# ScalarE instead of GpSimd waits for the scatter-add to land, and the gate columns are loaded after a later gather

**Profiler page.** How to read it: one execution, slowest core, us unless ns; L and a number is a source line. 1 busy time by engine, 2 the same in 40 slices (tenths; PEclk the granted TensorE clock), 3 DMA queues, 4 the chain that set the end, 5 groups by cost and what they waited for, 6 DMA issues and landing times. The chain is left out here.

```text
span 1220.3 us, 30559 instructions
## 1 busy us (share of the span) xinstructions
PE 1106.0 (91%) x7823; PEld 879.6 (72%) x7824; DVE 864.4 (71%) x2059; ACT 281.8 (23%) x549; POOL 370.7 (30%) x535
## 2 busy tenths in 40 slices
PE   6889888899998999889989988997999999999997
PEld 4777666677876777767767876875477888877775
DVE  3777668679787878778778785886766535666862
ACT  3665211221212121221211211212001212212111
POOL 1024323233232333333333242342213222323231
PEclk8997989899999999999999998998999999999999
DMA  8999645557566656567466665665257646777962
GB/s 314 366 364 378 205 157 161 158 173 189 172 175 170 174 172 182 164 179 183 138 181 181 172 178 145 177 180 106 39 169 244 220 138 197 218 246 219 299 210 99
DMA packets 117144, 237.73 MB, mean 195 GB/s; under 512 B 19683, under 2 KB 60819, under 8 KB 116986
## 3 DMA queue, kind: packets, MB, share of 16 engines
q1 hardware_dynamic: 36266, 104.43, 26.7%
q10 hardware_dynamic: 64304, 90.34, 23.5%
q0 software_dynamic: 16544, 42.61, 14.8%
HBM read 161.36 MB, written 76.75 MB: 195 GB/s over the span
## 5 line engine op out<-in xcount | busy, mean ns | idle before, releaser
L1611 PE MATMUL moe_ps_y<-weights,moe_h_hi 128*128 (+1 forms) x616 | 260.9, 424 | 24.1 <-issue 16.5
L1611 PE MATMUL moe_ps_h<-weights,moe_x_hi 128*128 (+1 forms) x640 | 254.8, 398 | 17.3 <-ACT moe_x_hi L1682 8.5
L1612 PE MATMUL moe_ps_y<-weights,moe_h_hi 128*128 (+1 forms) x616 | 251.7, 409 | 0.0
L1612 PE MATMUL moe_ps_h<-weights,moe_x_hi 128*128 (+1 forms) x640 | 250.3, 391 | 0.0
L1451 DVE SCALAR_TENSOR_TENSOR moe_bank<-moe_weighed,cols_wide 128x512 f32<-128x512 f32 x306 | 202.0, 715 | 11.8 <-POOL moe_y L1585 11.8
L1740 DVE SCALAR_TENSOR_TENSOR moe_h_lo<-moe_h_moved,moe_h_hi 128x256 fp32r<-128x256 f32 x308 | 110.0, 419 | 112.1 <-ACT moe_h_hi L1691 112.0
L1616 PE MATMUL moe_ps_h<-weights,moe_x_lo 128*128 (+1 forms) x640 | 171.4, 390 | 0.0
L149 DVE TENSOR_TENSOR weights<-stage,weights (+1 forms) x128 | 156.7, 1226 | 19.5 <-DVE weights L143 19.5
L1611 PEld LDWEIGHTS moe_ps_y<-weights,moe_h_hi 128*128 128x128 f32 x616 | 123.2, 200 | 55.8 <-issue 30.7
L1611 PEld LDWEIGHTS moe_ps_h<-weights,moe_x_hi 128*128 128x128 f32 x640 | 120.9, 189 | 53.1 <-issue 28.7
L1616 PE MATMUL moe_ps_y<-weights,moe_h_lo 128*128 (+1 forms) x616 | 152.2, 389 | 0.0
(11 more groups left out here) (277 smaller groups left out, 1076.4 us busy)
## 6 DMA issues: line engine op xcount, KB each, us to landing
stage<-in_w SPq DMA_DIRECT2D x128, 512.0 KB, 4.4
h_d<-moe_h_turned ACTq DMA_DIRECT2D x80, 512.0 KB, 3.2
moe_h_moved<-h_d ACTq DMA_DIRECT2D x320, 128.0 KB, 4.2
v_sb<-in_v SPq DMA_DIRECT2D x24, 520.0 KB, 5.7
k_sb<-in_k SPq DMA_DIRECT2D x24, 368.0 KB, 6.1
x_d<-zero SPq DMA_DIRECT2D x27, 260.0 KB, 6.1
q_sb<-in_q SPq DMA_DIRECT2D x24, 256.0 KB, 4.6
x_d<-x_sb ACTq DMA_DIRECT2D x24, 256.0 KB, 5.9
```

Of the source, the lines that this page charges most:

```text
L1611: pe.matmul(out, a_hi, b_hi, start=(i == 0), stop=False)
L1612: pe.matmul(out, a_hi, b_lo, start=False, stop=False)
```

**Timings so far.**

| what | value |
|---|---|
| median of 3 runs | 1217.91 us (1213.72 to 1223.01) |
| the profiled execution, own time | 1222.03 us |
| its span | 1220.3 us |
| granted TensorE clock, mean | 0.963 |
| TensorE matmul busy | 1106.0 us, 91% |
| VectorE busy | 864.4 us, 71% |
| ScalarE busy | 281.8 us, 23% |
| GpSimd busy | 370.7 us, 30% |
| DMA | 237.73 MB, mean 195 GB/s |

**Computes.**

```python
# attention: q, k, v of (4, 8, 768, 64), chunks of 32 queries see 16 keys left, 8 right and 8 memory keys
x = attention(q, k, v, mem_k, mem_v)              # (3072, 512)
# stage one: top 2 of 8 experts
noisy = x @ w_gate + log1p(exp(x @ w_noise)) * noise
top2, top2_w = top_2(noisy), softmax_of_top_2(noisy)
for e in range(8):
    for k in range(2):
        mask = top2[:, k] == e
        out[mask] += top2_w[mask, k, None] * (relu(x[mask] @ w1[e]) @ w2[e])   # w1 (512, 1024), w2 (1024, 512)
# stage two: the best of 8 experts by out @ w_gate2
out2[mask] = prob[mask, None] * (relu(out[mask] @ w1_2[e]) @ w2_2[e])
```

**Change tried.** GpSimd's `free_row`, which waited for the scatter of tile t to land and then raised `y_free`, is gone. ScalarE's `hand_over` waits on the count of landed scatters itself. ScalarE's loop for stage one is a new one, `add_scalar_loop`: the hand-over of tile u stands behind the park of tile u+3, where the old loop had it at the end of its turn, behind the fetch and ahead of the activation of the next transposed tile. In `add_rows` GpSimd waits for the hand-over ahead of its copy of the row numbers, not behind it. SyncE waits for three gathers of the main buffer ahead of `load_cols`, and so ahead of `load_rest` too. The dot products of the last tile no longer wait for `y_free`; the last `weigh` waits for the scatter.

```diff
--- before.py
+++ after.py
@@ -518,6 +518,7 @@
             sp.wait_ge(s("gathered"), 16)
             x.load_first(sp, NSTAGE - 1)
             sp.wait_ge(sem("place_done"), 3)
+            sp.wait_ge(s("gathered"), EARLY * 16)
             x.load_cols(sp, gate_d)
             x.load_rest(sp)
 
@@ -528,7 +529,6 @@
 
         @block.gpsimd
         def _(pool):
-            pool.sem_inc(s("y_free"), 1)
             pool.sem_inc(z.s("y_free"), 1)
             pool.sem_inc(s("tailed"), 1)
             make_constants(pool, c, sem)
@@ -586,7 +586,6 @@
             x.keep_gate(pool, EARLY + 1)
             x.gather(pool, EARLY + 2)
             x.add_rows(pool, 0)
-            x.free_row(pool, 0)
             x.add_loop(pool, 1, m)
             pool.sem_inc(sem("x2_whole"), 1)
 
@@ -907,11 +906,10 @@
             x.high_h(act, 1, end=True)
             x.weigh(act, 0)
             x.fetch(act, 2)
-            x.hand_over(act, 0)
             x.high_x(act, 3)
             act.wait_ge(sem("tabled"), 1)
-            m = x.tiles(act)
-            x.scalar_loop(act, 2, m)
+            m = x.tiles_but_two(act)
+            x.add_scalar_loop(act, 1, m)
 
             for j in range(NSTAGE):
                 act.wait_ge(sem(f"stage_in{j}"), (E + 1) * (16 * NCHUNK // NSTAGE) + 16)
@@ -1442,9 +1440,7 @@
         if isinstance(t, int) and t == 0:
             dve.wait_ge(self.sem("cols_in"), 32)
             dve.wait_ge(self.sem("y_tail"), 2)
-        elif last:
-            dve.wait_ge(s("y_free"), t)
-        elif lo == 0 and not end:
+        elif lo == 0 and not end and not last:
             dve.wait_ge(s("tailed"), t + 1)
         for e in range(lo, hi):
             dve.wait_ge(s("dotted"), t * LOGITS + (2 * LOGITS + e - 2))
@@ -1570,6 +1566,9 @@
 
         s = self.s
         y, to_row = self.xg_b if end else self.y, self.to_row_end if end else self.to_row
+        if not end and not last:
+            pool.wait_ge(s("handed"), t + 2)
+            pool.nop(nofuse=True)
         row = self.row_of(pool, t, self.routes.early_out, self.routes.out)
         pool.tensor_copy(to_row[:, :], row).then_inc(s("to_row"), 1)
 
@@ -1577,8 +1576,6 @@
         if end or last:
             pool.wait_ge(s("scattered"), t * 16)
             pool.wait_ge(s("y_ready"), t + 2)
-        else:
-            pool.wait_ge(s("handed"), t + 2)
         pool.wait_ge(s("dotted"), self.dots_done(t))
         if not end and not last:
             pool.nop(nofuse=True)
@@ -1588,11 +1585,6 @@
         at = bass.IndirectOffsetOnAxis(ap=to_row[:, 0:1].bitcast(U32), axis=0)
         pool.indirect_dma_start(self.y_rows, at, y[:, :], None, bounds_check=NPAD - 1,
                                 oob_is_err=True, compute_op=ALU.add).then_inc(s("scattered"), 16)
-
-    def free_row(self, pool, t):
-
-        pool.wait_ge(self.s("scattered"), t * 16 + 16)
-        pool.sem_inc(self.s("y_free"), 1)
 
     def x_transposes(self, pe, t, second=False):
         xg = self.xg_b if second else self.xg
@@ -1696,7 +1688,9 @@
         s = self.s
         act.wait_ge(s("l2_done"), t + 2)
         to = self.xg_b if end else self.weighed if self.add and not last else self.y
-        if last or not self.add and not end:
+        if self.add and last:
+            act.wait_ge(s("scattered"), (t - 1) * 16)
+        elif not self.add and not end:
             act.wait_ge(s("y_free"), t if last else t + 1)
         elif not end and not (isinstance(t, int) and t == 0):
             act.wait_ge(s("dotted"), t * LOGITS + 2 * LOGITS)
@@ -1711,7 +1705,8 @@
 
         s = self.s
         act.wait_ge(s("y_ready"), t + 2)
-        act.wait_ge(s("y_free"), t + 1)
+        if not (isinstance(t, int) and t == 0):
+            act.wait_ge(s("scattered"), t * 16)
         act.nop(nofuse=True)
         act.copy(self.y[:, 0:DM], self.weighed[:, :]).then_inc(s("handed"), 1)
 
@@ -1816,20 +1811,37 @@
         self.splits(dve, frm, mid)
         self.low_h(dve, m + 1)
 
+    def add_scalar_loop(self, act, begin, m):
+
+        def tile(u, end=False):
+            self.high_x(act, u + 4)
+            self.park(act, u + 3)
+            self.hand_over(act, u)
+            self.high_h(act, u + 2, end=end)
+            self.weigh(act, u + 1)
+            self.fetch(act, u + 3)
+
+        tile(begin - 1)
+        with act.Fori(begin, m) as u:
+            tile(u)
+        tile(m, end=True)
+        self.hand_over(act, m + 1)
+        self.high_h(act, m + 3, last=m + 2)
+        self.weigh(act, m + 2, end=True)
+        self.weigh(act, m + 3, last=True)
+
     def scalar_loop(self, act, begin, m):
 
         def tile(t, end=False):
             self.high_x(act, t + 2)
             self.park(act, t + 1)
             self.high_h(act, t, end=end)
-            if end and not self.add:
+            if end:
                 self.fetch(act, t + 1)
                 self.weigh(act, t - 1)
             else:
                 self.weigh(act, t - 1)
                 self.fetch(act, t + 1)
-            if self.add:
-                self.hand_over(act, t - 1)
 
         with act.Fori(begin, m) as t:
             tile(t)
@@ -1855,11 +1867,8 @@
             self.keep_gate(pool, t + (EARLY + 1))
             self.gather(pool, t + (EARLY + 2))
             self.add_rows(pool, t)
-            self.free_row(pool, t)
         self.add_rows(pool, m)
-        self.free_row(pool, m)
         self.add_rows(pool, m + 1)
-        self.free_row(pool, m + 1)
         self.add_rows(pool, m + 2, end=True)
         self.add_rows(pool, m + 3, last=True)
         pool.wait_ge(s("gathered"), m * 16 + 64)
```

**Predicted.** TensorE was taken to bound stage one, delayed by late gathers: 1.55 us a tile, about 77 us in all. Two thirds of that, 1 us a tile over 50 tiles, is 50 us, so 1168 us, range 1145 to 1198.

**After the run.** Run time went down by 7.1%.

The kernel after takes 1135.13 us (median of 4 runs, 1130.09 to 1137.67), the kernel before 1220.46 us beside it. The ratio is 0.9288, with a 95% interval of 0.9212 to 0.9365: 85 us less. The predicted 1168 us and the lower end of its range, 1145 us, both lie above the measured time.

The account below looks back on a forecast made before the run.

Parts of the forecast that it names:

- the ring: GpSimd in stage one: scatter, wait for its landing, gate and gather, next scatter; 12.06 us against TensorE's 11.38 us.
- two thirds, 1 us a tile: Stage one: share of the 1.55 us a tile loss expected back, 50 us over 50 tiles.
- The discount: Stage one: not all 77 us expected, for VectorE's 10.4 us of work a tile and tiles with more weight splits.
- helps a little: ScalarE in stage one: the park now goes ahead of its wait for the scatter's landing; no size given.
- perhaps 3 us: Later column load: keeps traffic off one early gather, about 3 us of a 6.0 us wait; may hold VectorE's first dot products.
- The strongest way to be slower: Scatter lands after the park, ScalarE delays the h activation, second product waits 0.5 us in 50 tiles: 1243 us; slower 0.03.

**Why the prediction had the direction right and the size wrong.**

**The main cause.** GpSimd no longer stands still between its scatter and the next gather until the scatter has landed. With that wait alone put back the kernel took 1196.6 us instead of 1135.1 us, its transposes waited 35.0 us for gathers instead of 4.9, and a tile took 12.64 us instead of 11.30. With the wait back beside ScalarE's old order it cost 74 us (1212.8 against 1138.5 us). This part of the reasoning, a ring of scatter, landing, gather, next scatter that takes 12.06 us against TensorE's 11.38 us, was right: with the wait back a turn of the ring measured 12.27 us, and in the kernel after TensorE was busy for all of 200 to 700 us. The 12.06 us is one of the ring's shorter turns, though. GpSimd's scatters in the kernel before, 165 to 830 us (duration in ns, first and last start in us):

```profile
L1589 POOL DMA_INDIRECT x_d<-moe_y,moe_to_row x49: 1603/1616/2565, 193.5 to 821.9; - x49
```

They came 628.4 / 48 = 13.09 us apart. So the ring by itself is some 0.7 us a tile too long, about 34 us of 50 tiles, and the rest came on top. The prediction did not have to know this, because it took its loss from the pitch and not from the ring.

**The step that failed: "two thirds, 1 us a tile".** The prediction found 1.55 us a tile of loss (a mean of 12.93 us from one tile to the next against 11.38 us for an undisturbed one) and then took off a third, because VectorE has some 10.4 us of work a tile and tiles with more weight splits would hold TensorE. All of it came back, and a little more: 12.93 to 11.30 us, 1.63 us a tile, 81 us in 50 tiles. The little more is the two short turns at the start, which are in the mean of 12.93 us but not in the 11.38 us. With the full 1.55 us the same sum would have given 77 us and 1141 us, 6 us above the measured 1135 us. VectorE was busy for 89% of the loop after the change, and that cost nothing. With 0.68 us of idle work added to each tile it was busy for 94% and the kernel took 1135.7 us. Only with 2.28 us added, at 98% busy, did VectorE set the pace: 12.26 us a tile, 1187.3 us. The discount had no row behind it: in stage one of the kernel before TensorE waited for VectorE once, 0.4 us, and a busy share is not a wait. The 10.4 us itself was near enough: 446.79 us in 500 us are 10.1 us of work a tile.

**The stalls cost more than their own length, and that was counted rightly.** TensorE's waits for gathers in the kernel before came to 37.0 us, less than half of the 81 us that the loop lost. Three of its other waits there, 165 to 860 us (total us, times, longest us):

```profile
PE moe_ps_y L1611 <- issue: 15.5, 20, 1.2
PE moe_ps_h L1611 <- ACT moe_x_hi L1682: 7.7, 7, 1.7
PE moe_ps_h L1458 <- DVE moe_h_turned L1731: 0.4, 1, 0.4
```

Behind some of the stalls TensorE also ran at the lower of its two clock levels. The timeline of the kernel before, from 208 us, and the busy view of 226 to 230 us (us and instructions of PE, PEld, DVE, ACT and POOL, then granted TensorE clock, DMA share, GB/s):

```profile
208.84 0.65 PE L1604 MATMUL moe_ps_x<-ident,moe_xg 128*128 128x128 f32 x4 [1.11 <-DMA moe_xg<-x_d,moe_from_row]
...
224.52 0.66 PE L1604 MATMUL moe_ps_x<-ident,moe_xg 128*128 128x128 f32 x4 [2.01 <-DMA moe_xg<-x_d,moe_from_row]
226.11 0.79 PE L1611 MATMUL moe_ps_y<-weights,moe_h_hi 128*128 x1 [0.93 <-issue]
226.70 0.63 PE L1612 MATMUL moe_ps_y<-weights,moe_h_hi 128*128 x1
227.13 0.63 PE L1611 MATMUL moe_ps_y<-weights,moe_h_hi 128*128 x1
```

```profile
226.00:230.00 4.00, 3.89 (x9) 3.12 (x10) 2.63 (x8) 1.11 (x2) 0.18 (x1) 0.50 0.50 162
```

After a wait of 2.01 us and another of 0.93 us the granted clock was 0.50, the 1.2 GHz level, and products started every 0.43 us instead of every 0.23 us. Behind a shorter wait, the 1.11 us at 208.8 us, it stayed at 1.00 (209 to 217 us). Over 200 to 700 us the mean granted clock was 0.97 before and 1.00 after; it was 1.00 too with the 2.28 us of idle VectorE work, where TensorE's waits for VectorE were 1.2 us at most. The Trainium skill, page "TensorE: Matmul & The Clock Gate", section "What's actually happening", says that the array's clock has just two states, 2.4 and 1.2 GHz; the two rates in this trace agree. Estimated from rows: about 31 us of gather waits in the loop (37.0 less the first, 6.0), 15.5 us of waits named "issue" ahead of second products, 7.7 us for late x activations and 0.03 x 646 = 19 us of clock make 73 us. The kernel after has 3.0 us of gather waits left in the same stretch, so this accounts for about 70 of the 81 us. The prediction took the loss from the time per tile and not from the waits, and so caught all of these together.

**ScalarE's order: "helps a little" holds once the ring is open, and falls short beside it.** The prediction said that doing the park ahead of ScalarE's wait for the landing helps a little. With ScalarE's old order put back alone the kernel took 1138.5 us, 3 us more and within the runs' scatter, although ScalarE waited 317 us for landings ahead of the x activation. With GpSimd's wait back as well it took 1212.8 us against 1196.6 us with the wait alone, 16 us. So the order mattered measurably only while the ring was too long.

**The later column load: "perhaps 3 us" was wrong.** With the columns loaded as early as before the kernel took 1134.9 us, no more than with the late load. The late load takes 3.5 us off one gather's wait (5.43 to 1.91 us) and puts 2.96 us on the next one's. VectorE did wait once for the columns, 6.1 us, as the prediction said that it may; TensorE waited 0.4 us for VectorE from 176 to 300 us.

**The strongest way to be slower did not happen.** The fear was that ScalarE stands on the landing ahead of the h activation, so that the second product waits 0.5 us a tile, 1243 us. After the change TensorE waited once for the h activation in the loop, 1.9 us.

**Left open:** With GpSimd's wait and ScalarE's old order both put back the kernel took 1212.8 us, the kernel before beside it 1220.6 us; which small part of the change gives the last 8 us is not known. Nor is it shown how the stalls and the slower clock stretch the ring from 12.06 to 13.1 us, or how late x activations turn into the 16 us of ScalarE's order.

**What to carry to other kernels.**

Where an engine that issues transfers in program order waits for one of them to land, that wait delays every transfer behind it; add up the ring from issue to the next issue, and if it is longer than the bottleneck's turn, move the wait to an engine that has the time, here one that already waited for the same landing. When a stall is taken away, price it by the mean time of a turn against an undisturbed one, not by its own wait row, which held less than half of the loss here (37.0 of 81 us). Don't take a discount for an engine's busy share: here up to 94% busy cost nothing and 98% set the pace; it is a wait on that engine in the trace, or its work in a turn against the time of a turn, that shows where it binds.

**What was not expected of the hardware.**

The scatter lands a little later in the faster loop, and the loop still runs at TensorE's pace. DMA traffic over 200 to 700 us rose from 173 to 199 GB/s. The median from issue to landing of the scatter went from 5.6 to 6.2 us, that of the gather from 4.8 down to 4.1 us; why the gather lands sooner is not shown. The issues of the kernel before, then of the kernel after (KB left out for indirect ones; us to landing):

```profile
moe_xg<-x_d,moe_from_row POOLq DMA_INDIRECT x81, 4.8
x_d<-moe_y,moe_to_row POOLq DMA_INDIRECT x52, 5.6
```

```profile
moe_xg<-x_d,moe_from_row POOLq DMA_INDIRECT x81, 4.1
x_d<-moe_y,moe_to_row POOLq DMA_INDIRECT x52, 6.2
```

The Trainium skill, page "DMA: Bandwidth & Descriptors", section "Anatomy of one DMA — SWDGE (gpsimd) path", gives a transfer issued by GpSimd a fixed 2.0 us and 436 GB/s. An estimate by it for the scatter's 128 x 520 x 4 bytes is 2.0 + 0.6 = 2.6 us. The traces show more than twice that for this row-wise adding scatter, and they decide: by the estimate GpSimd's wait would have been 3 us shorter, and the ring of 12.06 us would have fitted under TensorE's 11.38 us.
